# A new order of steps on every engine, and unit-matrix matmuls in another bank

**Trace summary.** The page is one execution under the profiler, slowest core; times in us unless marked ns, Lnnn a source line. Parts: engine busy times, 40 slices in busy tenths (PEclk is TensorE's granted clock), DMA queues, the critical chain, the costliest instruction groups (busy, mean ns, idle before and its releaser), DMA issues.

```text
span 707.1 us, 15716 instructions
## 1 busy us (share of the span) xinstructions
PE 692.0 (98%) x6490; PEld 465.6 (66%) x6490; DVE 396.2 (56%) x880; ACT 385.9 (55%) x824; POOL 65.2 (9%) x94
## 2 busy tenths in 40 slices
PE   9899999989999999999999999999999999999998
PEld 8557864568547864676467646784588457855873
DVE  6888797774575447543743486627543663352120
ACT  5577884466575555365545674546465554452230
POOL 2120127230000000220000000220000000000000
PEclk9999999999999999999999999999999999999999
DMA  9489966863066506431253167521523164023000
GB/s 273 97 197 196 275 160 163 168 134 57 21 120 130 110 5 116 101 94 45 57 88 77 23 143 134 125 71 25 118 46 60 23 133 92 2 39 74 17 16 30
DMA packets 158518, 68.12 MB, mean 96 GB/s; under 512 B 144368, under 2 KB 147952, under 8 KB 158448
## 3 DMA queue, kind: packets, MB, share of 16 engines
q1 hardware_dynamic: 158448, 67.13, 43.9%
HBM read 26.74 MB, written 4.72 MB: 44 GB/s over the span
## 4 chain that ended last, share of the span: by engine, by line
PE 80%; DVE 8%; ACT 6%; DMA 3%; issue 2%; POOL 0%; SPq 0%; ACTq 0%; POOLq 0%; DVEq 0%
PE banks L816 24%; PE banks L797 23%; PE banks L779 12%; PE banks L766 11%; PE banks L745 4%; PE banks L718 4%; DMA pT<-halves 3%; DVE halves L901 2%; ACT prob L1052 2%; PE banks L707 1%; ACT halves L1060 1%; DVE nmax L888 1%; PE banks L825 1%; ACT WH L1076 1%; DMA lnT<-ln_split 1%
## 5 line engine op out<-in xcount | busy, mean ns | idle before, releaser
L797 PE MATMUL banks<-x2T_hi,WH 128*128 128x256 f16 x576 | 157.2, 273 | 1.1 <-ACT gbuf L1125 0.5
L797 PE MATMUL banks<-x2T_lo,WH 128*128 128x256 f16 x576 | 157.0, 273 | 0.0
L797 PE MATMUL banks<-x2T_hi,WL 128*128 128x256 f16 x576 | 157.0, 273 | 0.0
L1052 ACT ACTIVATE prob<-banks,nmax 128x64 f32<-128x64 f32 (+8 forms) x144 | 75.2, 525 | 75.4 <-DVE nmax L888 44.1
L816 PE MATMUL banks<-WH,gT_hi 128*128 128x512 f16 x288 | 109.4, 380 | 0.0
L816 PE MATMUL banks<-WH,gT_lo 128*128 128x512 f16 x288 | 109.2, 379 | 0.0
L816 PE MATMUL banks<-WL,gT_hi 128*128 128x512 f16 x288 | 109.2, 379 | 0.0
L981 DVE SCALAR_TENSOR_TENSOR gT_lo<-gbuf,gT_hi 128x512 f16<-128x512 f32 x72 | 50.3, 710 | 96.8 <-ACT gT_hi L1132 96.5
L901 DVE SCALAR_TENSOR_TENSOR halves<-prob,rinv,halves 128x64 f16<-128x64 f32 (+8 forms) x144 | 83.6, 593 | 36.9 <-ACT halves L1060 36.5
L1060 ACT ACTIVATE halves<-prob,rinv 128x64 f16<-128x64 f32 (+8 forms) x144 | 76.0, 556 | 51.3 <-DVE rinv L896 34.3
L779 PE MATMUL banks<-lnT,WH 128*128 128x256 f16 x576 | 95.9, 273 | 0.0
(11 more groups left out here) (94 smaller groups left out, 991.0 us busy)
## 6 DMA issues: line engine op xcount, KB each, us to landing
w_raw<-w SPq DMA_DIRECT2D x12, 512.0 KB, 4.9
out<-osb SPq DMA_DIRECT2D x18, 256.0 KB, 2.9
q_raw<-q SPq DMA_DIRECT2D x16, 256.0 KB, 3.4
k_raw<-k SPq DMA_DIRECT2D x12, 288.0 KB, 3.4
ln_raw<-w SPq DMA_DIRECT2D x6, 512.0 KB, 4.2
v_raw<-va SPq DMA_DIRECT2D x12, 256.0 KB, 2.9
own_raw<-w SPq DMA_DIRECT2D x4, 512.0 KB, 5.2
pT<-halves SPq DMA_TRANSPOSE x80, 3.7
```

The lines of the kernel that those rows point to most:

```text
L797: mm = pe.matmul(banks[:, MI_BANK[n % 2], G * j:G * (j + 1)], w2i(b, c, m), (x2T_hi, x2T_lo)[a][:, c], start=(c == 0 and i == 0), stop=(c ...
L1052: act.activation(prob[:, at:at + width(blk)], scores[:, at:at + width(blk)], ACT.Exp, bias=nmax[:, u % 2, i:i + 1], scale=1.0, accum_out=r ...
```

**Timings so far.**

- median of 3 runs: 708.85 us (708.51 to 708.88)
- span of the profiled execution: 707.1 us
- TensorE (PE) busy: 692.0 us, 98%
- VectorE (DVE) busy: 396.2 us, 56%
- ScalarE (ACT) busy: 385.9 us, 55%
- GpSimd (POOL) busy: 65.2 us, 9%
- unit-matrix matmuls: 250, between 1.5 and 62 us

**Reference program.**

```python
# attention: q, k, v are (4, 8, 576, 64), blocks of 64 positions
scores = scale * np.matmul(q, k.transpose(0, 1, 3, 2))
scores = np.where(block_i >= block_j, scores, -1e9)
attn = softmax(scores)                      # with 1e-09 in the denominator
x = np.matmul(attn, v)                      # -> (2304, 512)
# first network: w_in (512, 1024), w_out (1024, 512)
h = x @ w_in
solu = h * softmax(h)
x = (solu - mean) / np.sqrt(var + 1e-06) * g_ln @ w_out
# second network: w_in (512, 2048), w_out (2048, 512)
h = x @ w_in
x = (h * np.tanh(softplus(h))) @ w_out      # Mish
```

**Patch.** All nominal times are replaced, so PLAN and with it the order on each engine is new. "store" has nominal times of its own; before, SyncE took the store at the place where ScalarE had the copy. The filler is dealt out anew (250 unit matmuls before, 248 after) and writes to bank 2 (the first output bank of the second network) where it wrote to bank 4, and the wait ahead of its eleventh stretch is gone. The arithmetic, the tiles, the buffers and all other waits are the same.

```diff
-WARM = (33, 17, 8, 32, 4, 28, 7, 8, 4, 8, 56, 32, 13)
-WARM_EARLY = 10
+WARM = (26, 14, 11, 38, 8, 12, 12, 8, 24, 7, 44, 6, 38,)
 STEPS = {
-    "warm": [(n,) for n in range(13)],
+    "warm": [(n,) for n in range(len(WARM))],
...
     "copy_out": [(r, i) for r in range(GROUPS) for i in range(TPG)],
+    "store": [(r, i) for r in range(GROUPS) for i in range(TPG)],
 }
...
 TIMES = {
-    "warm": (620, 905, 1045, 1438, 1601, 2040, 2163, 2261, 2402, 2614, 5214, 5810, 6014),
+        "warm": (150, 660, 872, 1042, 1538, 1696, 1897, 2102, 2373, 4390, 4557, 5166, 5312),
...
-                if kind == "copy_out":
+                if kind == "store":
                     store(*of)
...
             def warm(n):
-                if n == WARM_EARLY:
-                    pe.wait_ge(a_done, 1)
                 for _ in range(WARM[n]):
-                    pe.transpose(banks[:, BA, 0:P], ident[:], ident[:])
+                    pe.transpose(banks[:, MO_BANK[0], 0:P], ident[:], ident[:])
```

More of the change, by code:

```diff
@@ L202 @@
     "copy_out": [(r, i) for r in range(GROUPS) for i in range(TPG)],
+    "store": [(r, i) for r in range(GROUPS) for i in range(TPG)],
 }
-WARM = (33, 17, 8, 32, 4, 28, 7, 8, 4, 8, 56, 32, 13)
-WARM_EARLY = 10
 TIMES = {
-    "warm": (620, 905, 1045, 1438, 1601, 2040, 2163, 2261, 2402, 2614, 5214, 5810, 6014),
-    "score": (620, 652, 905, 1045, 1438, 1601, 2261, 2402, 2951, 3402, 3757, 4175, 5214, 6014, 7234, 8965, 9987,
[5 rows of a table removed]
-    "max": (795, 935, 970, 1100, 1912, 2004, 2357, 2595, 3112, 3487, 3905, 4269, 5393, 6211, 7382, 9139, 10328,
[5 rows of a table removed]
-    "exp": (843, 863, 983, 1003, 1263, 1396, 1536, 1560, 2136, 2208, 2316, 2350, 2722, 2756, 2792, 2826, 3295, 3339,
[9 rows of a table removed]
-    "invert": (904, 1199, 1881, 1973, 2418, 2452, 2878, 2909, 3405, 3874, 4239, 5631, 6326, 6719, 8319, 9978, 11028,
[5 rows of a table removed]
[L241 to L244, removed]
[9 rows of a table removed]
-    "low": (1135, 1174, 1345, 1489, 2072, 2092, 2204, 2224, 2518, 2549, 2658, 2689, 3035, 3066, 3204, 3236, 3575,
[9 rows of a table removed]
-    "turn": (941, 1349, 2087, 2273, 2522, 2767, 3078, 3284, 3668, 4015, 5378, 5990, 7296, 7549, 9804, 10057, 11135,
[5 rows of a table removed]
-    "value": (2040, 2163, 2474, 2614, 3013, 3195, 3604, 3677, 5297, 5356, 5810, 7175, 9706, 9782, 10708, 10814,
[5 rows of a table removed]
-    "x_high": (2673, 3741, 7452, 10902, 14070, 15458, 17656, 22036, 27919, 29014, 31317, 35821, 37539, 42487, 44146,
-        46884, 51572, 54085, 58667, 62960),
-    "x_low": (2737, 3813, 7684, 10967, 14127, 15582, 17839, 22514, 25629, 29267, 31741, 36568, 39114, 43082, 44091,
-        46952, 51348, 54153, 60652, 61878),
-    "load_q": (1672, 3968, 5942, 8794, 9578, 13765, 14881, 16650, 21032, 22302, 29657, 29801, 34395, 40661, 43633,
-        46156, 48626, 48578),
-    "q_first": (545,),
-    "q_high": (1201, 2245, 4461, 8117, 12640, 14004, 17042, 17049, 20128, 22819, 27973, 32487, 35076, 35914, 42482,
-        44205, 47744, 49082, 52151),
-    "q_low": (1268, 2321, 5037, 8166, 12710, 14075, 16524, 17277, 21760, 24330, 28044, 32558, 35146, 38066, 42423,
-        44710, 47815, 50297, 56051),
-    "k_first": (387, 607),
-    "v_first": (659, 952),
-    "load_k": (2413, 2461, 10614, 11461, 12549, 13717, 22350, 17037, 23926, 27667, 40709, 37210, 42945, 43681),
-    "load_v": (3871, 4338, 6173, 12770, 13448, 14017, 14645, 26982, 28642, 29705, 30332, 41439, 44144, 45261, 45920),
-    "k_split": (1801, 2255, 2799, 2940, 12403, 12994, 13513, 14215, 23645, 27526, 27912, 28045, 42804, 43204, 43531,
-        44192),
-    "v_split": (1858, 4176, 4774, 6795, 12837, 13688, 14205, 14769, 28382, 28637, 29874, 30327, 43905, 44139, 44861,
-        45931),
-    "g_scale": (1645,),
-    "load_w": (4289, 4434, 3453, 5846, 5894, 6317, 6269, 6505, 6986, 7200, 7248, 7034, 7501, 8746, 8842, 9529, 10009,
-        10566, 11087),
-    "w_high": (1044, 1302, 1442, 1585, 5501, 5755, 5998, 6123, 6703, 6797, 7295, 7813, 7908, 8181, 8384, 8541, 8914,
-        9126, 9345, 9570),
-    "w_low": (1230, 1522, 1653, 3282, 5662, 5924, 6068, 6357, 6813, 6973, 7561, 7923, 8039, 8349, 8609, 8818, 9024,
-        9392, 9516, 9776),
-    "w2_split": (9923, 10561, 11098, 11626),
-    "solu_in": (2630, 3056, 3238, 3465, 3887, 4026, 4238, 4377, 9577, 9848, 10061, 10320, 11093, 11222, 11352, 11555,
[6 rows of a table removed]
-    "softmax_exp": (3790, 4729, 10196, 11903, 19492, 19498, 27924, 27929, 32615, 33286, 42465, 42472, 47609, 48200,
-        54369, 55260, 62961, 62965),
-    "weigh": (4096, 4887, 10737, 12022, 18487, 19294, 25760, 26625, 32897, 33699, 40094, 40873, 47760, 48468, 54655,
-        55419, 61994, 62758),
-    "squares": (4254, 4957, 10951, 12006, 19493, 19560, 27925, 27931, 32850, 33806, 42468, 42475, 47810, 48502,
-        54639, 55403, 62962, 62966),
-    "variance": (4358, 5087, 11059, 12280, 18630, 19605, 26045, 26874, 33040, 33987, 40301, 41073, 48096, 48725,
-        54798, 55562, 62137, 62901),
-    "root": (4427, 5198, 11421, 12349, 19495, 19708, 27926, 27932, 33251, 34059, 42469, 42476, 48165, 48886, 54958,
-        55826, 62963, 63061),
-    "norm_ln": (4477, 5248, 11471, 12567, 18878, 19796, 26166, 26998, 33554, 34311, 40447, 41226, 48215, 49073,
-        55008, 55876, 62347, 63111),
-    "ln_high": (4634, 5357, 11805, 12766, 19496, 19858, 27927, 27934, 33705, 34674, 42471, 42477, 48334, 49211,
-        54993, 55921, 62964, 63228),
-    "ln_low": (4756, 5516, 12164, 12879, 19157, 20063, 26479, 27266, 33842, 34787, 40758, 41497, 48610, 49340, 55288,
-        56144, 62627, 63379),
-    "turn_ln": (4884, 5644, 11631, 12866, 19071, 20037, 23974, 27250, 34189, 34604, 40757, 41535, 48674, 48940,
-        52830, 55871, 61534, 62957),
-    "solu_out": (6092, 6258, 6389, 6520, 6651, 6782, 6913, 7044, 13501, 13632, 13846, 14071, 14210, 14398, 14611,
[8 rows of a table removed]
-    "table": (7634, 9716, 15631, 17526, 22885, 27918, 30141, 32232, 37217, 39437, 44811, 46754, 51727, 53723, 59025,
-        60951, 63363),
-    "mish_in": (7313, 7478, 7609, 7740, 7871, 8003, 8133, 8264, 8395, 8530, 8661, 8834, 9043, 9184, 9315, 9446,
[9 rows of a table removed]
-    "mish": (7764, 8068, 8332, 8635, 8862, 9074, 9440, 9664, 15761, 15813, 16009, 17043, 17046, 17048, 17050, 17474,
[4 rows of a table removed]
-    "g_high": (8002, 8478, 8687, 8799, 9008, 9220, 9507, 10071, 15865, 17039, 17044, 17045, 17047, 17219, 17708,
[4 rows of a table removed]
-    "g_low": (8247, 8546, 8755, 8942, 9254, 9321, 9900, 10606, 15933, 16288, 16639, 16748, 16865, 17287, 17776,
[4 rows of a table removed]
-    "mish_out": (10190, 10449, 10579, 10880, 11749, 11888, 12018, 12170, 12299, 12429, 12558, 12761, 12891, 13020,
[9 rows of a table removed]
-    "copy_out": (17038, 19488, 21845, 27914, 29802, 32396, 37211, 42461, 44145, 45146, 51569, 53978, 58661, 62958,
-        65143, 67757, 68128, 68853),
@@ new lines @@
+        "warm": (150, 660, 872, 1042, 1538, 1696, 1897, 2102, 2373, 4390, 4557, 5166, 5312),
+        "score": (628, 644, 856, 1026, 1512, 1670, 2106, 2293, 2892, 3270, 3628, 4043, 5132, 5811, 6946, 8420, 9758,
[5 rows of a table added]
+        "max": (734, 767, 892, 1062, 1730, 1846, 2568, 2688, 2971, 3353, 3758, 4121, 5218, 5898, 7078, 8507, 9852,
[5 rows of a table added]
+        "exp": (779, 808, 842, 978, 1259, 1464, 1593, 1622, 1998, 2038, 2083, 2123, 2640, 2679, 2760, 2799, 3141,
[9 rows of a table added]
+        "invert": (925, 1095, 1790, 1818, 2227, 2338, 2748, 2858, 3325, 3730, 4093, 5445, 5833, 6672, 8620, 9621,
[5 rows of a table added]
@@ new lines @@
+        "pad": (132, 147, 2259, 2385, 3296, 4153, 5286, 6078, 11640, 11655, 13446, 13540, 14416, 14853, 15813,
+        16391, 20613, 20798, 24079, 24253, 27886, 28370, 29493, 30604, 34180, 34607, 36923, 37049, 41383, 41832,
+        43449, 44108, 46442, 46610, 49089, 49989, 51636, 51762, 57299, 57913),
+        "high": (1012, 1036, 1135, 1340, 1852, 1876, 1906, 1930, 2267, 2302, 2382, 2417, 2844, 2879, 2919, 2953,
[9 rows of a table added]
+        "low": (1202, 1222, 1247, 1414, 1942, 1961, 1986, 2005, 2365, 2398, 2497, 2529, 2893, 2932, 3058, 3090,
[9 rows of a table added]
@@ new lines @@
+        "turn": (1262, 1454, 2001, 2127, 2451, 2583, 2986, 3144, 3552, 4179, 4924, 5716, 6573, 7271, 9512, 10123,
[5 rows of a table added]
+        "value": (1862, 1879, 2266, 2392, 2849, 2952, 3486, 3520, 4372, 4539, 5293, 7022, 9422, 9971, 10039, 10587,
[5 rows of a table added]
+        "x_high": (2457, 3605, 7464, 10675, 13769, 15150, 17777, 21847, 25318, 28784, 32103, 35278, 38380, 42755,
+        44188, 46763, 50487, 54145, 59231, 61643),
+        "x_low": (2628, 3670, 8648, 10737, 13903, 15262, 17842, 22076, 25380, 29093, 32164, 36252, 38553, 42841,
@@ new lines @@
+        44757, 46825, 50732, 54225, 59292, 61683),
+        "load_q": (1580, 3318, 3774, 6336, 7493, 14043, 14573, 15690, 16624, 21405, 23965, 29631, 33701, 34549,
+        35400, 42529, 45537, 48632),
```

(53 more changed lines are left out.)

**Forecast.** The prediction took TensorE to bound the kernel and summed 708.85 - 0.7 (filler) - 1.5 (idle time and low clock at the start) = 706.6 us, likeliest between 703.2 and 710.0 us.

**After the run.** New time over old: 1.0064, so slower.

The changed kernel takes 712.54 us (median of 4 runs, 711.58 to 715.27), against 708.69 us before: a ratio of 1.0064, 95% interval 1.0045 to 1.0082. The text goes by the ratio, which makes it slower by about 4.5 us; the two medians alone differ by 3.9 us. The profiled execution has a span of 710.4 us, 3.3 us more than before.

The account below looks back on a forecast made before the run.

Parts of the forecast that it names:

- TensorE bounds the kernel and only idle time, filler and clock can change: Whole kernel: TensorE is busy 692.0 of 707.1 us; only 15.1 us idle, unit-matrix matmuls and lower-clock losses can change.
- the filler saves 0.7 us: TensorE's unit matmuls: seven fewer at 180 ns in the first stretch, five more at 117 ns later, give -0.7 us.
- the bank and the dropped wait give nothing: Filler on TensorE: the other bank and the semaphore wait dropped from the eleventh filler were expected to give nothing.
- the start sheds 1 to 2 us of idle time and low clock: Start of the kernel, where VectorE is busy 35.0 of 40 us: 1 to 2 us less idle time and low clock.
- SyncE's new order can only shorten waits for transposes: SyncE's queue: moving the store behind its copy can shorten only waits for transposes, 1.2 us in all.
- the steady part keeps its 6 us of waits: Steady part of the kernel, after the start: TensorE was expected to keep about 6 us of waits.
- scores waiting twice as long for exponentials: Steady part: ScalarE's and VectorE's new order costs another 5.1 us, time about 711.5 us; chance of slower overall 0.25.
- first MoE matmuls: TensorE matmuls that wait for the low half of x, 2.2 us of idle time before the change.

**Why the prediction was wrong.**

The main cause of the loss is the new order in the queue of loads that SyncE issues. Two weight pieces, 1 MB that is not needed until later, were issued ahead of a 512 KB piece that ScalarE comes to at 72.3 us. That piece landed 8.04 us after its issue (4.9 us before the change), and ScalarE waited 2.25 us for it. The high half of the second network's input stood behind in ScalarE's fixed order, so TensorE idled 2.0 us and then ran some 3 us at half clock (1.2 GHz). With those two loads alone put back behind the needed piece, the kernel took 710.8 us and the ratio to the kernel before fell from 1.0063 to 1.0020 (1.0004 to 1.0035): some 3 of the 4.5 us, clear of the noise, though the size is uncertain by more than 1 us. The same early loads, a third piece and ScalarE's order with them, put into the kernel before raised it from 708.8 to 711.8 us; there TensorE's wait of 2.05 us came by way of GpSimd, whose split of the attention's values waited for a load behind the same pieces.

- **That TensorE bounds the kernel and only idle time, filler and clock can change: right.** Its busy time was 692.0 us before and after, and the 3.3 us between the profiled executions are idle time.
- **That the filler saves 0.7 us: right in direction, a little too large.** Seven unit matmuls fewer in the first stretch were priced at 180 ns, the mean of all 33. The stretch of 26 took 5.06 us and that of 33 took 5.93 us, so the seven removed had cost 0.87 us, 124 ns each; the slow ones come first, and those stayed. All stretches add up to 32.2 us before and 31.7 us after, 0.5 us less.
- **That the bank and the dropped wait give nothing: nothing in the traces speaks against it.** No row shows filler waiting for anything but the unit matrix in either kernel. Neither was run by itself, and nor was the moved store.
- **That the start sheds 1 to 2 us of idle time and low clock: wrong, it is a draw.** Both kernels reach the output weights of the first network at 63.5 us. From 20 to 60 us the changed one gained some 1.6 us of clock and lost 2.0 us in gaps. Three waits for transposes of 1.30, 0.88 and 1.34 us stand in the start now, one of 0.37 us before.
- **That SyncE's new order can only shorten waits for transposes: this step failed, and it decided the outcome.** The prediction looked at the moved store alone and priced SyncE's queue by what TensorE waited for directly, 1.2 us; the new order of the loads it put at nothing, without a reason. But the queue also carries the weights, whose landing ScalarE waits for, and there the old order had been good enough to leave no trace on TensorE. A wait that the new order creates has no row in the old profile: here it was 2.25 us on ScalarE and 2.0 us, with the clock 3.7 us, on TensorE. The waits for transposes themselves grew, from 1.2 to 4.4 us.
- **That the steady part keeps its 6 us of waits: wrong on both sides.** Idle time from 200 to 500 us went from 2.2 us to none; from 60 to 100 us the loss by idle time and clock went from 0.5 to 3.7 us, and idle time from 100 to 170 us from 3.3 to 5.0 us.
- **The way to the slower side that was named, scores waiting twice as long for exponentials, was the wrong one, and that its 711.5 us came near was luck.** The waits of scores for exponentials fell, from 5.1 to 3.2 us. (By the prediction's own terms this way gives 708.85 - 0.7 - 1.5 + 5.1 = 711.75 us. Its "first MoE matmuls" are the input matmuls of the first network.)

Open is the rest of 0.1 to 0.2%. Moving six ready matmuls of TensorE into the gap ahead of a transposed tile, beside the two loads, gave 1.0013, which is not distinguishable from 1.0020; the waits moved. So nothing shows one cause for it. Open too is what the third weight piece and the keys cost, which the new order also took ahead of the needed piece: with only the two pieces put back it landed after 6.0 us, not 4.9.

Moving only ScalarE's step on the second network's input ahead of the late weight piece brought back about 1.9 us and not the 3.5 us expected (ratio 1.0037, 1.0024 to 1.0050): TensorE's wait of 2.0 us went, and 1.14 us of wait for the first Mish result came some 5 us later. That repairing the load helps more than repairing the order of the engine that waits for it is what the two ratios suggest, 1.0020 and 1.0037, but their intervals overlap.

**What to carry to other kernels.**

When the order of steps changes on an engine with little to do, look at the loads that it issues: a load taken ahead can delay the loads behind it (8.04 us in place of 4.9 here), and a late one reaches the bounding engine through whatever stands behind it in another engine's fixed order. Compare the two orders for the loads first, and ask of each that is hoisted which needed one it overtakes; the old profile has no row for the wait that this makes. A mean over a stretch (180 ns for a unit matmul) must not be used as the price of its last members.

**What the runs showed of the hardware.**

A gap of TensorE does not always cost the clock. In one profiled execution of the changed kernel a wait of 2.02 us that ended at 77.5 us was followed by a granted clock of half speed (1.2 GHz); in another, a wait of 2.11 us in the same place was followed by full clock. These are TensorE's stretches of 2 us in the first:

```profile
76.00:78.00 2.00, 0.46 (x3) 0.84 1.15 216
78.00:80.00 2.00, 2.00 (x11) 0.50 0.91 272
80.00:82.00 2.00, 2.00 (x17) 0.81 0.99 356
```

A matmul of 128x256 took 0.42 us there and 0.27 us at full clock. So equal kernels spread: of ten runs of the changed kernel, timed again, the two with a mean granted clock of 1.000 took 710.1 and 710.7 us, the three at 0.995 took 714.2 to 715.1 us. The mean of the granted clock over those ten is 0.9973, over the 19 runs of the kernel before beside them 0.9989: by that, an estimate, some 1.1 us of the 4.5 us (0.16% of 709 us) come by way of the clock. The runs at full clock alone tell of more: the three such runs of the changed kernel, of 14 in all, average 710.8 us, and 26 of 44 of the kernel before 708.5 us, so about 2.3 us are left there and up to 2 us go with the lower clock. How the loss splits between gaps and clock is not settled by these few runs. With the two loads put back the mean clock was 0.9987.
